# Tokens of later blocks turned by VectorE and through memory in place of TensorE's transposes, in an attention, gated-MLP and mixer chain

## The diff under test

For the tiles of blocks 2 to 8 (tile number 8 and up, `PE_TURNS`) VectorE turns `xu` in blocks of 32x32 into one of two buffers `u_blocks`. SyncE stores this buffer to `blocks_d` and gathers it from there into `raw` by four DMAs of 32 partitions each, which put the blocks in their places, so `raw` has another layout (tile, 32-row block, chunk, 32 columns) and the steps that read it use views of it. Blocks 0 and 1 are turned as before. The sums of a block's tiles, before two to each of slots 0 and 1, are spread over five slots: tile 0 and tile 1 of block b+2 in slots 1 and 2 of block b, tiles 2 and 3 of block b+1 in slots 0 and 1. In the first pair of the attention every tick's list is put in another order: scores, values, exp, norm, split, normalise, v, turn.

```diff
@@ -63,6 +63,8 @@
     stages = [(v, "split", at - 2), (attention, "scores", k), (v, "norm", at - 1), (attention, "values", k - 2),
               (attention, "exp", k), (attention, "normalise", k), (v, "v", at), (attention, "turn", k - 1)]
+    if attention and v:
+        stages = [stages[n] for n in (1, 3, 4, 2, 0, 5, 6, 7)]
     return [(stage, t) for wanted, stage, t in stages if wanted and 0 <= t < T]
@@ -176,6 +179,17 @@
+def sums(k):
+
+    s, nxt = k % 4, k // 4 + 1
+    if k < 2:
+        return [("r1", 4 + 2 * k), ("b", 5 + 2 * k)]
+    if k < 4:
+        return [("r1", 6 + k)]
+    tiles = {0: [("r1", nxt, 2)], 1: [("r1", nxt, 3), ("b", nxt + 1, 0)], 2: [("r1", nxt + 1, 1)], 3: []}[s]
+    return [(place, 4 * b + j) for place, b, j in tiles if b < NB]
+
+
 def pe_slot(k):
@@ -184,13 +198,10 @@
         extra.setdefault(place, []).append((step, a))
-    nxt = prepared(k)
-    if nxt is not None and s < 2:
-        t = 4 * nxt + 2 * s
-        at("r1", "lr", t)
-        at("r3", "turn_u", t)
-        at("b", "lr", t + 1)
-        at("c", "turn_u", t + 1)
+    for place, t in sums(k):
+        at(place, "lr", t)
+        if t < PE_TURNS:
+            at({"r1": "r3", "b": "c"}[place], "turn_u", t)
     z = Z_BLOCKS.get(b)
@@ -216,14 +227,13 @@
         extra[0].append(("item", (b, T4)))
     if nxt is not None:
-        if s < 2:
-            t = 4 * nxt + 2 * s
-            extra[2].append(("turn_u", t))
-            extra[3].append(("turn_u", t + 1))
-        elif s == 2:
+        if k < 2:
+            extra[2].append(("turn_u", 4 + 2 * k))
+            extra[3].append(("turn_u", 5 + 2 * k))
+        if s == 2:
             extra[0].append(("item", (nxt, B11)))
             extra[2].append(("item", (nxt, T2)))
-        else:
+        elif s == 3:
             extra[2] += [("item", (nxt, T3)), ("item", (nxt, B22)), ("item", (nxt, B21))]
@@ -270,14 +280,12 @@
     if z and (s == 1 or s == 0 and b):
         before.append(("zsplit", (z, 2 * s)))
+    for place, t in sums(k):
+        (early if place == "r1" else before).extend([("lr", t)] + [("turn_u", t)] * (t >= PE_TURNS))
     if nxt is not None:
-        if s < 2:
-            t = 4 * nxt + 2 * s
-            early.append(("lr", t))
-            before.append(("lr", t + 1))
-        elif s == 2:
+        if s == 2:
             before += [("combine", (nxt, 0)), ("combine", (nxt, 1)), ("combine", (nxt, 2)), ("item", (nxt, B11))]
-        else:
+        elif s == 3:
             before += [("item", (nxt, T2)), ("combine", (nxt, 3))]
@@ -402,7 +410,7 @@
         u_items = put("u_items", [P, 10, 2, 2, NW], F32R, end["c2"])
         assert place["u_items"] + 16 * NW <= place["vg_h"] and end["u_items"] <= place["ws_h"]
-        raw = put("raw", [P, KC, 2 * NW], F32, place["ws_h"])
+        raw = put("raw", [P, 4, 4, KC, HB], F32, place["ws_h"])
         partial = put("partial", [P, 4, DM], F32, place["ws_h"])
@@ -411,7 +419,8 @@
         prods = put("prods", [P, 8, NW], F32, end["hid"])
         o_sb = put("o_sb", [P, 4, DM], F32, end["prods"])
-        assert end["o_sb"] <= end["y_sb"]
+        u_blocks = [put("u_blocks0", [P, 4, KC, HB], F32, end["o_sb"]), put("u_blocks1", [P, 4, KC, HB], F32, place["blocks"])]
+        assert end["u_blocks0"] <= end["y_sb"]
         zx_h = put("zx_h", [P, 3, DM], F32R, place["qk_in"])
@@ -438,6 +447,7 @@
         u_d = nc.dram_tensor("u_d", (NT, P, DM), F32, kind="Internal").ap()
+        blocks_d = nc.dram_tensor("blocks_d", (4, P, 4, KC * HB), F32, kind="Internal").ap()
         part_d = nc.dram_tensor("part_d", (NT, P, DM), F32, kind="Internal").ap()
@@ -451,10 +461,18 @@
             return u_items[:, 6 + n]
+        def quarter(c, j):
+
+            return raw[:, 2 * j:2 * j + 2, :, 2 * c:2 * c + 2].rearrange("p j r c i -> p c (j r) i")
+
+        def by_32(a):
+
+            return a.rearrange("p c (x i) -> p c x i", i=HB)
+
         def source(e):
-            return {B11: raw[:, 0:2, 0:NW], B21: raw[:, 2:4, 0:NW], B22: raw[:, 2:4, NW:2 * NW], T3: raw[:, 0:2, NW:2 * NW],
-                    T1: t1_sb[:], T2: t2_sb[:], T4: t2_sb[:]}[e]
+            return {B11: quarter(0, 0), B21: quarter(1, 0), B22: quarter(1, 1), T3: quarter(0, 1),
+                    T1: by_32(t1_sb[:]), T2: by_32(t2_sb[:]), T4: by_32(t2_sb[:])}[e]
@@ -580,13 +600,32 @@
             def load_x2(b, j):
                 if b:
-                    sp.wait_ge(turned, 4 * (b - 1) + j + 1)
+                    if b <= 2:
+                        sp.wait_ge(turned, 4 * (b - 1) + j + 1)
+                    else:
+                        sp.wait_ge(u_blocked, 4 * (b - 3) + j + 1)
                     sp.wait_ge(u_stored[j], 16 * b)
                 sp.dma_start(xu[:, j], x2_d[(4 * b + j) // T, (4 * b + j) % T]).then_inc(xu_landed[j], 16)
             def store_u(b, j):
                 sp.wait_ge(u_ready, 4 * b + j + 1)
                 sp.dma_start(u_d[4 * b + j], xu[:, j]).then_inc(u_stored[j], 16)
+
+            def spill_u(b, j):
+
+                sp.wait_ge(u_blocked, 4 * b + j - PE_TURNS + 1)
+                if b >= 3:
+                    sp.wait_ge(u_moved[j], 64 * (b - 2))
+                sp.dma_start(blocks_d[j], u_blocks[j % 2][:].rearrange("p b c i -> p b (c i)")).then_inc(u_spilled[j], 16)
+                store_u(b, j)
+
+            def gather_u(b, j):
+
+                sp.wait_ge(u_spilled[j], 16 * (b - 1))
+                sp.wait_ge(item_lo, ITEMS * b)
+                for c in range(4):
+                    src = blocks_d[j].rearrange("(r k) b x -> k r b x", r=4)[:, :, c]
+                    sp.dma_start(raw[c * HB:(c + 1) * HB, j].rearrange("p r c i -> p r (c i)"), src).then_inc(u_moved[j], 16)
@@ -646,18 +685,44 @@
                     for n in {0: [3], 1: [4], 2: [6, 7], 3: [8]}[s]:
                         load_z(z, n)
-                if nxt is not None and s < 2:
-                    store_u(nxt, 2 * s)
+                if k < 2:
+                    store_u(1, 2 * s)
                 if z and s == 1:
                     load_z(z, 5)
-                if nxt is not None:
-                    if s < 2:
-                        store_u(nxt, 2 * s + 1)
-                        if nxt + 1 < NB:
-                            load_x2(nxt + 1, 2 * s)
-                            load_x2(nxt + 1, 2 * s + 1)
-                    else:
-                        store_item(nxt, B11 if s == 2 else T2)
+                if k < 2:
+                    store_u(1, 2 * s + 1)
+                    load_x2(2, 2 * s)
+                    load_x2(2, 2 * s + 1)
+                elif k < 4:
+                    store_item(1, B11 if s == 2 else T2)
+                    if k == 3:
+                        load_x2(3, 0)
+                    spill_u(2, s - 2)
+                elif s == 0 and nxt is not None:
+                    if b == 1:
+                        load_x2(3, 1)
+                    gather_u(nxt, 0)
+                    gather_u(nxt, 1)
+                    spill_u(nxt, 2)
+                    gather_u(nxt, 2)
+                elif s == 1 and nxt is not None:
+                    if nxt + 1 < NB:
+                        load_x2(nxt + 1, 2)
+                    spill_u(nxt, 3)
+                    gather_u(nxt, 3)
+                    if nxt + 1 < NB:
+                        spill_u(nxt + 1, 0)
+                elif s == 2 and nxt is not None:
+                    store_item(nxt, B11)
+                    if nxt + 1 < NB:
+                        load_x2(nxt + 1, 3)
+                        spill_u(nxt + 1, 1)
+                    if nxt + 2 < NB:
+                        load_x2(nxt + 2, 0)
+                elif s == 3 and nxt is not None:
+                    if nxt + 2 < NB:
+                        load_x2(nxt + 2, 1)
+                    store_item(nxt, T2)
                 if s == 3 and b + 1 in Z_BLOCKS:
@@ -930,16 +995,20 @@
                 act.wait_ge(turned, t + 1)
                 if t >= 4:
-                    act.wait_ge(item_lo, ITEMS * (t // 4))
-                nc.scalar.copy(raw[:, :, t % 4 * P:(t % 4 + 1) * P],
-                               ps[:, 6].rearrange("p (c n) -> p c n", c=KC)).then_inc(turned_out, 1)
+                    act.wait_ge(item_lo, ITEMS)
+                nc.scalar.copy(raw[:, t % 4].rearrange("p r c i -> p c r i"),
+                               ps[:, 6].rearrange("p (c r i) -> p c r i", c=KC, r=4)).then_inc(turned_out, 1)
             def item_step(b, e):
                 if b == 0 and e != B11:
                     act.wait_ge(y_done, T * PAIRS)
                 if e in (B11, T2, B21):
                     if e == B11:
-                        act.wait_ge(turned_out, 4 * b + 4)
+                        if b < 2:
+                            act.wait_ge(turned_out, 4 * b + 4)
+                        else:
+                            for n in range(4):
+                                act.wait_ge(u_moved[n], 64 * (b - 1))
                     if b >= 2:
@@ -948,7 +1017,7 @@
```

(46 more changed lines are left out.)

## What the kernel has to compute

```python
# attention, (8, 8, 576, 64), chunks of 64
scores = scale * np.matmul(q_c, k_c.transpose(0, 1, 2, 4, 3))
attn = exp(scores - max); attn = attn / (sum(attn) + 1e-09)
out = np.matmul(attn, v_c)
# gated MLP, x (8, 576, 512), w_in (512, 1024)
h = np.maximum(x @ w_in, 0.0); u, v = h[..., :512], h[..., 512:]
v_n = (v - mean(v)) / np.sqrt(var(v) + 1e-06)
v_s = np.einsum('ts,bsd->btd', w_spatial, v_n) + b_spatial[None, :, None]
x = (u * v_s) @ w_out
# mixer, U (576, 32), V (32, 576), w_ch1 (512, 2048), w_ch2 (2048, 512)
xt = x.transpose(0, 2, 1)
h = xt @ U @ V
u = x + h.transpose(0, 2, 1)
ch = np.maximum(u @ w_ch1, 0.0) @ w_ch2
return u + ch
```

## The kernel as it stood

| | |
|---|---|
| time, median of three | 1306.16 us |
| the profiled execution's own time | 1307.23 us |
| its span | 1305.6 us |
| TensorE busy | 1282.5 us (98%) |
| VectorE busy | 711.3 us (54%) |
| ScalarE busy | 598.7 us (46%) |
| DMA moved | 185.11 MB, 107,964 packets, 142 GB/s on average |
| transposes of `xu` on TensorE (L1426) | 144, from 480.2 to 850.2 us |
| copies of turned tiles by ScalarE (L934) | 36, 590 ns each |
| VectorE's transpose of a 128x512 tile in attention (L1065) | 711 ns |
| store of `xu` to memory, issue to landing | 3.0 us |

### Profiler output for the unedited kernel

How to read it: one execution, slowest core, us unless ns; L and a number is a source line. 1 busy time by engine, 2 the same in 40 slices (tenths; PEclk the granted TensorE clock), 3 DMA queues, 4 the chain that set the end, 5 groups by cost and what they waited for, 6 DMA issues and landing times.

```text
span 1305.6 us, 25094 instructions
## 1 busy us (share of the span) xinstructions
PE 1282.5 (98%) x9684; PEld 1149.0 (88%) x9684; DVE 711.3 (54%) x1240; ACT 598.7 (46%) x1255; POOL 253.4 (19%) x333
## 2 busy tenths in 40 slices
PE   6999999999999999999999999999999999999998
PEld 5899789889978987888898899999989999989987
DVE  6858547844864557845646544444734444334434
ACT  4545535634563346545555544445533333333332
POOL 5403111210311255300000000005910011101110
PEclk9999999999999999999999999999999999999999
DMA  9233403421340457436445425336732554245521
GB/s 315 72 98 87 142 1 90 127 76 41 88 128 1 122 168 275 154 130 217 172 139 209 159 106 194 154 124 223 258 111 106 205 210 155 100 165 210 204 88 48
DMA packets 107964, 185.11 MB, mean 142 GB/s; under 512 B 46864, under 2 KB 55184, under 8 KB 107600
## 3 DMA queue, kind: packets, MB, share of 16 engines
q1 hardware_dynamic: 97056, 148.19, 33.6%
q0 software_dynamic: 10800, 35.40, 7.4%
HBM read 112.77 MB, written 70.78 MB: 141 GB/s over the span
## 4 chain that ended last, share of the span: by engine, by line
PE 84%; DVE 7%; ACT 4%; issue 3%; DMA 1%; POOL 1%; SPq 0%; DVEq 0%; ACTq 0%
PE ps L1253 18%; PE ps L1254 17%; PE ps L1255 17%; PE ps L1437 9%; PE ps L1436 9%; PE ps L1435 9%; PE ps L1426 1%; DMA qk_in<-in_qkv 1%; DVE vg_l L1119 1%; DVE p_sb L1060 1%; ACT pt_sb L823 1%; DVE ssum L1054 1%; PE ps L1270 1%; DVE ssum L1056 1%; PE ps L1297 1%
## 5 line engine op out<-in xcount | busy, mean ns | idle before, releaser
L1435 PE MATMUL ps<-u_items,c1w 128*128 128x256 f32 x848 | 240.4, 284 | 1.2 <-POOL c1w L749 1.2
L1437 PE MATMUL ps<-u_items,c1w 128*128 128x256 f32 x848 | 240.4, 284 | 0.0
L1436 PE MATMUL ps<-u_items,c1w 128*128 128x256 f32 x848 | 240.3, 283 | 0.0
L1253 PE MATMUL ps<-c,hid 128*128 128x512 f32 x576 | 228.9, 397 | 0.0
L1254 PE MATMUL ps<-c,hid 128*128 128x512 f32 x576 | 227.3, 395 | 0.0
L1255 PE MATMUL ps<-c,hid 128*128 128x512 f32 x576 | 224.5, 390 | 0.0
L1188 DVE TENSOR_TENSOR prods<-prods 128x512 f32<-128x512 f32 x72 | 51.7, 719 | 267.5 <-ACT prods L993 267.5
L1435 PEld LDWEIGHTS ps<-u_items,c1w 128*128 128x128 f32 x848 | 162.2, 191 | 11.8 <-POOL c1w L749 1.6
L1436 PEld LDWEIGHTS ps<-u_items,c1w 128*128 128x128 f32 x848 | 162.2, 191 | 9.2
L1437 PEld LDWEIGHTS ps<-u_items,c1w 128*128 128x128 f32 x848 | 162.2, 191 | 0.0
L1255 PEld LDWEIGHTS ps<-c,hid 128*128 128x128 f32 x576 | 108.3, 188 | 24.9
(11 more groups left out here) (148 smaller groups left out, 2822.8 us busy)
## 6 DMA issues: line engine op xcount, KB each, us to landing
items_d<-u_items SPq DMA_DIRECT2D x63, 512.0 KB, 3.4
u_items<-items_d SPq DMA_DIRECT2D x43, 512.0 KB, 8.8
qk_in<-in_qkv SPq DMA_DIRECT2D x36, 512.0 KB, 3.9
late_items<-items_d SPq DMA_DIRECT2D x20, 512.0 KB, 12.3
zx_raw<-x SPq DMA_DIRECT2D x36, 256.0 KB, 3.1
xu<-x SPq DMA_DIRECT2D x36, 256.0 KB, 3.0
u_d<-xu SPq DMA_DIRECT2D x36, 256.0 KB, 3.0
part_d<-o_sb POOLq DMA_DIRECT2D x36, 256.0 KB, 2.8
```

Source lines behind the costliest of these rows:

```text
L1253: nc.tensor.matmul(outs, lh, rh, start=first, stop=False)
L1435: nc.tensor.matmul(o, hi, u[:, 0, c], start=first and c == 0, stop=False, skip_group_check=True)
L1436: nc.tensor.matmul(o, hi, u[:, 1, c], start=False, stop=False, skip_group_check=True)
L1437: last = nc.tensor.matmul(o, lo, u[:, 0, c], start=False, stop=stop and c == 1, skip_group_check=True)
```

## On the chip

The edit saved 0.95% of the run time.

The changed kernel takes 1294.03 us (median of six runs, 1292.48 to 1295.27) against 1306.15 us before: a ratio of 0.9905, 95% interval 0.9895 to 0.9915, or 12.1 us less by the medians and 11 to 14 us by the interval. The profiled execution of it took 1292.48 us, with a span of 1290.8.

What follows compares the result with a forecast made beforehand. The prediction took TensorE's full stream to bound the kernel where the change acts. From 1306.2 us it took 12.6 for turns and 1.5 at the start, gave 1.5 back, and reached 1293.6; it predicted 1293.5 us, range 1288.5 to 1299.

Steps and rivals of the forecast that it cites:

- The price of a turn: TensorE's stream, blocks 2 to 8: each tile's four transposes cost 0.45 us, so removing 28 turns saves 12.6 us.
- The way through VectorE and memory: Blocks 2 to 8: VectorE has room for 28 transposes of about 0.7 us; store and gathers fit in most blocks.
- The strongest way to the other side: Store and gather late in all seven blocks, TensorE waiting 2.5 us each, twice that in 2 and 4: about 1309 us; slower 0.05.
- 1.5 us given back in blocks 2 and 4 by a late gather: A z load ahead of the fourth tile's store makes the gather end some 5 us into the third slot: 1.5 us lost.
- 1.5 us won at the start: First pair: moving values' subtraction forward wins 1.5 of TensorE's 3.3 us of waits, since other waits take their place.
- The sum: Whole kernel: 1306.2 - 12.6 - 1.5 + 1.5 = 1293.6 us.

## Afterwards

### Why the prediction was right

The main cause is that 28 tiles' turns left TensorE's stream, which bounds the kernel. With the four transposes of each tile put back into that stream and nobody reading them, everything else as changed, the kernel took 1304.57 us; the changed kernel takes 1294.03, so 10.5 of the 12.1 us are theirs. The rest is the new order of the attention's first pair: alone it took 1304.39 us, against 1306.36 of the kernel before measured beside it. That the two make 12.5 us and not 12.1 lies within the spread of the medians.

- **The price of a turn, 0.45 us by the distance of the starts, 12.6 us for 28.** It held. The distance at one place fell from 0.80 to 0.35 us, and in the first pass over the hidden width, blocks without z's steps or with the last one alone lost 0.44 to 0.47 us for each turn (45.70 to 43.83 us for slots 20 to 23, 44.91 to 43.14 for slots 24 to 27, four turns each). The record of a turn is misleading here: its transposes last 272 ns each, which would make 1.09 us a turn and 30 us in all, but they overlap each other and their neighbours. The Trainium skill (TensorE: Matmul & The Clock Gate, Part 4: PE-mode transpose) gives about 275 ns for a 128x128 bf16 transpose inside a kernel. The trace's 272 ns for float32 agrees with it as a duration; the time won shows that it isn't the price in a filled stream.
- **The way through VectorE and memory lies off the path.** It held. VectorE's 28 transposes took 711 ns each, as forecast, and with the transposes idly put back on TensorE the kernel was no slower than with the order alone (1304.57 against 1304.39 us): VectorE's turns, the stores, the gathers and the spread of the sums net to nothing. The strongest way to the other side, store and gather too late in all seven blocks with 2.5 us of TensorE's standing in each, came true for ScalarE and not for TensorE: ScalarE stood 12.0 us in front of gathered tokens, in six of the seven blocks, but TensorE shows one wait behind that, of 0.4 us. (The price of that way was also added up wrongly: 2.5 us in five blocks and 5 in two, on 1306.2 - 12.6 - 1.5 = 1292.1, make 1314.6 us and not 1309.) The Trainium skill (VectorE: DVE Perf Modes, Rules for kernel authors) advises TensorE for a 128x128 transpose wherever its result may lie in PSUM. Here, where TensorE is full and VectorE half idle, the measurement decides the other way. The Trainium skill (VectorE: DVE Perf Modes, The three transpose paths) says that VectorE turns 32x32 blocks only. Here the gathers supply the placing of the blocks; without store and gathers the mixer's slots are 0.8 us shorter in all.
- **1.5 us given back in blocks 2 and 4 by a late gather.** The mechanism held, the size was 0.8 us: with the trip through memory left out, only the third slots of these two blocks became shorter, by 0.15 and 0.66 us. The gather landed 5.9 us into the third slot of block 2 and 6.2 us into that of block 4 (710.6, the slot from 704.40), a microsecond later than forecast, and in block 4 cost TensorE 0.4 us of standing. That the loads for z (the product `xt @ U` of a later pair of batches) ahead of it in SyncE's queue make it late was shown by moving them behind: the gather of that block was issued 9.4 us into the second slot in place of 14.3, though the kernel then was no faster (1295.93 us), since ScalarE waited for z's tokens instead (5.1 us in block 4), and in two of its four executions TensorE's clock fell as well.
- **1.5 us won at the start.** This term was too small: 2.0 us by the times and 2.2 by the start of the first turn (480.20 to 477.99 us). The step behind it was that of TensorE's 3.3 us of waits for the subtraction that makes the low part of the attention's output, in the first pair, about half is won, since other waits take their place. It was wrong in kind. The longest of the five waits, 2.1 us, stayed (2.0 with the order alone); the four short ones, 1.2 us of idle time, went, and nothing took their place: from 32 to 64 us TensorE was busy for 30.8 of 32 us before and for all 32 with the order alone. By the distance between starts they were worth 1.8 us. What held that subtraction up was what stood ahead of it in VectorE's list, the norm and the low part of `vg` (the normalised `v` of the gated MLP) with its wait for ScalarE: 6.4 us of such waits in the first 75 us, 2.2 of them ahead of those four places, and 0.8 us in all after the new order. These waits were in the profile of before. Which of the two steps counts for how much wasn't tested apart.
- **The sum.** By the terms as the traces show them, 12.6 + 2.2 - 0.8 = 14.0 us; the profiled executions differ by 14.8, the medians by 12.1. A part of the 14.8 can be the clock, which in the profiled execution of before fell to 1.2 GHz for some of the time from 506 to 514 us (below): the mixer's first two slots took 23.09 us there and 22.19 after, 0.9 us. It leaves about 14 us for the change, some 2 above the medians. The profiled execution after is also the shortest of its six. What made the others up to 2.8 us longer has no trace and stays open; a fall of the clock as in the one of before it was not, for the longest of the six has a mean granted clock of 1.000 like the shortest. So that the forecast sum of 1293.6 us lies 0.4 us from the measured 1294.03 is in part luck: with the start and the late gather at their measured sizes the sum would have been 1292.2.

### What to carry to other kernels

Price an instruction in a filled engine's stream by how far apart its neighbours start with and without it, not by its own duration: for overlapping transposes the two differ by a factor of 2.4 here. Work that an engine with room, plus a trip through memory, can do cost the bound engine next to nothing here, wherever its last landing came before the step that frees the bound engine's next buffer. In a queue that issues in order, look for the load that waits ahead of it, and leave a second tight load in the same slot in place unless both can be early. In a latency-bound start, read the waits of the engine that serves the bound one too: what stood ahead of one subtraction in VectorE's list there held TensorE up at four places by about half a microsecond each.

### What the runs showed of the hardware

- VectorE's transpose in 32x32 blocks cost the same with strided views on both sides as with flat ones: 711 ns for 128x512 float32 into `u_blocks`, as for the attention's flat tile before.

```profile
...
L1241 DVE STREAM_TRANSPOSE u_blocks<-xu x28: 711/711/714, 525.0 to 829.5; 128x512 f32<-128x512 f32 x28
...
```

- TensorE's granted clock fell to half for a stretch in some executions and not in others. In the windows of the kernel before (length, busy us (instructions), clock, DMA share, GB/s) it is 0.73 and 0.84 in two of 4 us, which at levels of 2.4 and 1.2 GHz is (0.27 + 0.16) x 4 = 1.7 us of full-speed work lost; first before, then after:

```profile
...
502.00:506.00 4.00, 3.25 (x23) 1.00 0.78 311
506.00:510.00 4.00, 3.17 (x18) 0.73 1.02 400
510.00:514.00 4.00, 4.00 (x26) 0.84 0.98 353
...
```

```profile
...
500.00:504.00 4.00, 3.04 (x21) 1.00 0.84 335
504.00:508.00 4.00, 3.39 (x28) 1.00 1.03 406
508.00:512.00 4.00, 4.00 (x30) 1.00 1.01 340
...
```

In both kernels TensorE stood idle for 0.6 to 1.0 us of each of these windows ahead of it (busy 3.25 and 3.17 of 4 before, 3.04 and 3.39 after); only one of the two was slowed. The traces with the new order alone and with the transposes put back show the same fall in the mixer's first two slots, the one with the loads for z moved shows it in block 4 behind a stand of TensorE, and the one without the trip through memory shows none there. One program seems to do both: of 19 executions of the kernel before, nine have a mean granted clock of 0.999, as the profiled one has, and ten 1.000; their medians, 1306.36 and 1306.17 us, lie 0.2 us apart. Some of the 1.7 us is taken back by waits that follow: the mixer's first two slots took 23.09 us before and 22.19 after, 0.9 us apart, and in the second of them TensorE waited 0.26 us for a copy by ScalarE before and 0.94 after. Single executions of one kernel lie up to 4.4 us apart here (1303.72 to 1308.11 with the new order alone), so a term of a microsecond has to be read from slots in the traces and not from times.
